# A recurrence kernel's start: the first four units' scaled operands are made in place, with three orders changed around them

**Profile.** The page is one execution under the profiler, slowest core; times in us unless marked ns, Lnnn a source line. Parts: engine busy times, 40 slices in busy tenths (PEclk is TensorE's granted clock), DMA queues, the critical chain, the costliest instruction groups (busy, mean ns, idle before and its releaser), DMA issues.

```text
span 1584.8 us, 37837 instructions
## 1 busy us (share of the span) xinstructions
PE 1461.1 (92%) x15888; PEld 1276.6 (81%) x15888; DVE 829.0 (52%) x1457; ACT 399.1 (25%) x814; POOL 367.3 (23%) x313
## 2 busy tenths in 40 slices
PE   3378789999999999999969999999999999999998
PEld 2266668878878977977958889999999999999997
DVE  7979768777777876944113343233323332333233
ACT  1022333333333333333323221111111111111111
POOL 6121545333332332312325302010020202020000
PEclk9977899999999999999989999999999999999999
DMA  8454683165066054030030320001010101000011
GB/s 220 132 145 117 183 210 102 45 169 135 5 184 155 6 155 123 1 85 24 1 108 1 90 67 29 8 0 36 0 37 0 36 0 36 0 0 0 0 50 50
DMA packets 87671, 108.71 MB, mean 69 GB/s; under 512 B 13630, under 2 KB 66686, under 8 KB 87542
## 3 DMA queue, kind: packets, MB, share of 16 engines
q1 hardware_dynamic: 86190, 106.17, 24.9%
q10 hardware_dynamic: 1352, 0.66, 0.2%
HBM read 75.94 MB, written 30.84 MB: 67 GB/s over the span
## 4 chain that ended last, share of the span: by engine, by line
PE 81%; DVE 11%; DMA 2%; issue 1%; POOL 1%; ACT 1%; SPq 1%; POOLq 0%; DVEq 0%; ACTq 0%
PE banks L1575 22%; PE banks L1585 21%; PE banks L875 10%; PE banks L884 9%; PE banks L644 2%; DVE tmp L1136 2%; DVE ld L1133 2%; PE banks L759 2%; DVE nvmak L1193 2%; PE banks L724 2%; PE banks L707 2%; PE banks L716 1%; PE banks L737 1%; PE banks L763 1%; PE banks L617 1%
## 5 line engine op out<-in xcount | busy, mean ns | idle before, releaser
L1575 PE MATMUL banks<-x2t,u 128*128 (+1 forms) x1536 | 376.7, 392 | 0.0
L1585 PE MATMUL banks<-u,hid 128*128 128x320 f32 x2304 | 362.5, 309 | 0.0
L1585 PEld LDWEIGHTS banks<-u,hid 128*128 128x128 f32 x2304 | 349.9, 188 | 13.1 <-issue 0.9
L1679 DVE SCALAR_TENSOR_TENSOR hid<-banks,hid 128x512 fp32r<-128x512 f32 x192 | 132.8, 692 | 404.5 <-ACT hid L1665 404.5
L1575 PEld LDWEIGHTS banks<-x2t,u 128*128 128x128 f32 x1536 | 282.4, 188 | 52.7
L1665 ACT ACTIVATE hid<-banks 128x512 fp32r<-128x512 f32 x192 | 114.9, 598 | 564.8 <-PE banks L1575 564.8
L875 PE MATMUL banks<-xt,wi 128*128 128x512 f32 x768 | 195.4, 398 | 14.6 <-POOL xt L1362 13.6
L884 PE MATMUL banks<-wo,hid 128*128 128x320 f32 x1152 | 183.5, 310 | 2.0 <-POOL hid L1367 1.6
L884 PEld LDWEIGHTS banks<-wo,hid 128*128 128x128 f32 x1152 | 174.5, 188 | 10.8 <-POOL hid L1367 3.8
L875 PEld LDWEIGHTS banks<-xt,wi 128*128 128x128 f32 x768 | 141.1, 190 | 43.3 <-POOL xt L1362 13.9
L1367 POOL TENSOR_TENSOR hid<-shared,hid 128x512 fp32r<-128x512 f32 x96 | 124.4, 1296 | 210.6 <-ACT hid L1048 210.6
(11 more groups left out here) (117 smaller groups left out, 1513.9 us busy)
## 6 DMA issues: line engine op xcount, KB each, us to landing
scaled_operands<-made SPq DMA_DIRECT2D x79, 192.4 KB
kb<-scaled_operands SPq DMA_DIRECT2D x46, 192.0 KB
made<-kbaw SPq DMA_DIRECT2D x38, 192.0 KB
made<-kbaw SPq DMA_DIRECT2D x41, 144.0 KB
raw<-w SPq DMA_DIRECT2D x8, 640.0 KB, 5.8
lam<-scaled_operands SPq DMA_DIRECT2D x46, 96.8 KB
at<-scaled_operands SPq DMA_DIRECT2D x46, 96.0 KB
raw<-w SPq DMA_DIRECT2D x8, 512.0 KB, 4.0
```

Source lines behind the costliest of these rows:

```text
L1575: mm = pe.matmul(self.p_up[f][:], self.u1[:, par, w, f * 128:(f + 1) * 128], self.xt[:, bass.ds(n, 1), x, :].rearrange("p o t -> p (o t)") ...
L1585: mm = pe.matmul(self.p_dn[t][:, 0:D], self.hid[:, f, h, t * 128:(t + 1) * 128], self.u2[:, par, w, f, :], start=(f == 0 and i == 0), stop ...
L1679: dve.scalar_tensor_tensor(out=ex.hid[:, f, 1, :], in0=ex.p_up[f][:], scalar=0.0, in1=ex.hid[:, f, 0, :].bitcast(F32), op0=ALU.max, op1=AL ...
```

**Timings so far.**

| What | Value |
|---|---|
| Median of 3 runs | 1586.53 us (1586.33 to 1588.02) |
| Profiled execution | 1586.63 us |
| Its span | 1584.8 us |
| Mean granted TensorE clock | 0.978 |
| PE busy | 1461.1 us (92%) |
| DVE busy | 829.0 us (52%) |
| ACT busy | 399.1 us (25%) |
| POOL busy | 367.3 us (23%) |
| DMA moved | 108.71 MB |

**Task.**

```python
for t in range(S):                       # 32 heads at once, state is 40 x 40
    y[t] = rt @ state
    Sa = einsum('bhde,bhe->bhd', state, at)
    state = state * wt[..., None] - outer(Sa, bt) + outer(vt, kt)
x = y as (3072, 320)
h = x @ w_in;  x = (h - tanh(h)) @ w_out
for e in range(4):
    out += p[:, e:e+1] * (relu(x @ w1[e]) @ w2[e])
```

**Change tried.** Units 0 to 3 (DIRECT) are scaled from their raw buffers straight into kb, at and lam of pairs 0 and 1. They are neither stored nor fetched, and the waits for those transfers become waits for the scaling. The raw operands of units 7 to 10 are loaded as soon as the unit before in their buffer is scaled. ScalarE issues the loads of r and v of pair 0 after two of the constants' steps, not all twelve. TensorE takes the scores of pair 0 after four diagonals instead of six, and VectorE its masks after six and seven prepared units instead of eight and nine.

```diff
+DIRECT = 4
+def stored(i):
+    return 32 * sum(slot(k) == slot(i) for k in range(DIRECT, i + 1))
+def fetched(p):
+    return 32 * (p // 2)
+    def made_kb(i):
+        return kb[:, i // 2, i % 2, :, :, :] if i < DIRECT else parts(i)[1]
+    def made_a(i):
+        return at[:, i // 2, i % 2, :, :] if i < DIRECT else parts(i)[2]
+    def made_lam(i):
+        return lam[:, i // 2, i % 2, :, :] if i < DIRECT else parts(i)[3]
@@ SyncE: load_raw
             if j is not None:
-                sp.wait_ge(op_stored[slot(j)], 32 * uses(j))
-                sp.wait_ge(lt_full, j + 1)
+                if j < DIRECT:
+                    sp.wait_ge(scaled, 2 * (j + 1))
+                else:
+                    sp.wait_ge(op_stored[slot(j)], stored(j))
+                    sp.wait_ge(lt_full, j + 1)
@@ SyncE: start
             for i in range(EARLY):
                 raw_parts(sp, i)
-            store_operands(0)
-            store_operands(1)
-            load_raw(7)
-            load_kb(0)
-            load_a(0)
-            for i in range(2, FIRST):
+            for i in range(EARLY, EARLY + DIRECT):
+                load_raw(i)
+            for i in range(DIRECT, FIRST):
                 store_operands(i)
-                if i < 6:
-                    load_raw(i + 6)
-                    if i == 3:
-                        load_decays(0)
-                elif i == 6:
-                    load_kb(1)
-                    load_a(1)
-                else:
-                    load_raw(i + 5)
+                if i == DIRECT + 1:
+                    load_raw(EARLY + DIRECT)
+                elif i >= EARLY:
+                    load_raw(i + RING)
@@ SyncE: pair
-                if p + 1 < NP:
+                if 0 < p < NP - 1:
                     load_decays(p + 1)
@@ TensorE: scores, start
-                pe.wait_ge(kb_in[p % 2], 32 * (p // 2 + 1))
-                pe.wait_ge(at_in[p % 2], 32 * (p // 2 + 1))
+                if 2 * p < DIRECT:
+                    pe.wait_ge(scaled, 2 * (2 * p + 2))
+                else:
+                    pe.wait_ge(kb_in[p % 2], fetched(p))
+                    pe.wait_ge(at_in[p % 2], fetched(p))
...
-            for i in range(6):
+            for i in range(4):
                 diagonal(i)
             scores(0, 0)
             natural(0, 0)
+            diagonal(4)
+            natural(0, 1)
+            scores(0, 1)
+            diagonal(5)
             diagonal(6)
-            natural(0, 1)
+            scores_low(0)
             diagonal(7)
-            scores(0, 1)
-            scores_low(0)
             for i in range(8, FIRST):
@@ ScalarE: start
-            act.wait_ge(set_p, SET_UP)
+            act.wait_ge(set_p, 2)
             load_r_parts(act, 0)
             load_v_parts(act, 0)
+            act.wait_ge(set_p, SET_UP)
             for i in range(4):
                 save_diagonal(i)
+            save_natural(0, 0)
+            save_diagonal(4)
+            save_natural(0, 1)
             load_v_natural_part(act, 0)
+            save_diagonal(5)
+            save_diagonal(6)
+            save_low(0)
             load_r_parts(act, 1)
...
@@ VectorE: start
+            dve.memset(lam[:, :, :, :, 0], 1.0).then_inc(set_v, 1)
+            dve.wait_ge(set_v, 4)
-            dve.wait_ge(set_v, 3)
-            for i in range(8):
+            for i in range(6):
                 prepare(i)
             dve.wait_ge(set_p, SET_UP)
             mask_scores(0, 0)
-            prepare(8)
+            prepare(6)
             mask_scores(0, 1)
+            prepare(7)
+            prepare(8)
+            save_low_rest(0)
             prepare(9)
-            save_low_rest(0)
             inverse_steps(0, INV_STEPS)
@@ GpSimd: scale, start
-            pool.tensor_tensor(out=kb_i..., in0=kb_i..., in1=w..., op=ALU.mult)
+            pool.tensor_tensor(out=made_kb(i)..., in0=kb_i..., in1=w..., op=ALU.mult)
-            pool.tensor_tensor(out=a_i, in0=a_i, in1=lam_i[:, :, 0:C], op=ALU.mult)
+            pool.tensor_tensor(out=made_a(i), in0=a_i, in1=lam_i[:, :, 0:C], op=ALU.mult)
...
-                if i < EARLY:
+                if i not in (5, 6, FIRST - 1):
                     pool.wait_ge(scanned, 2 * (i + 2))
                 scale(i)
```

More of the change, by code:

```diff
@@ L238, in parts @@
                 op[:, OP_LAM:OPW].rearrange("p (q t) -> p q t", q=2))
+    def made_kb(i):
[4 more added lines that the diff above has]
+        return lam[:, i // 2, i % 2, :, :] if i < DIRECT else parts(i)[3]
     def raw_parts(eng, i):
         to, a = raw_of(i), WW + OP_A
-        top, bottom = row_parts(before(i) is None)
+        top, bottom = row_parts(before(i) is not None)
         eng.dma_start(to[top, 0:a + 2 * C], kbaw[i, top, 0:a + 2 * C]).then_inc(raw_op_in[slot(i)], 16)
@@ L246, in raw_parts, with row_parts @@
         eng.dma_start(to[bottom, a:a + 2 * C], kbaw[i, bottom, a + 2 * C:a + 4 * C]).then_inc(raw_op_in[slot(i)], 16)
-    def row_parts(filled):
-        return slice(0, PR - ROWS if filled else ROWS), slice(PR - ROWS, PR)
+    def row_parts(again):
+        return slice(0, ROWS if again else PR - ROWS), slice(PR - ROWS, PR)
     def turned_input(p, which):
@@ L376, in store_operands @@
             sp.wait_ge(scaled, 2 * (i + 1))
-            for part in row_parts(i < 4):
+            for part in row_parts(True):
                 sp.dma_start(scratch[i, part, :], raw_of(i)[part, WW:MADE]).then_inc(op_stored[slot(i)], 16)
@@ L382, in both_units @@
             for i in (2 * p, 2 * p + 1):
-                sp.wait_ge(op_stored[slot(i)], 32 * uses(i))
+                sp.wait_ge(op_stored[slot(i)], stored(i))
             return scratch[2 * p:2 * p + 2, :, :].rearrange("j p w -> p j w")
@@ L391, in load_kb @@
                 sp.wait_ge(low_full, p - 1)
-            for part in row_parts(p < 2):
+            for part in row_parts(True):
                 sp.dma_start(kb[part, p % 2, :, :, :, :].rearrange("p j a q t -> p j (a q t)"), both[part, :, 0:OP_A])\
@@ L462, in raw_piece @@
                 last = LAST_RAW[piece_slot(i)]
-                sp.wait_ge(op_stored[slot(last)], 32 * uses(last))
+                sp.wait_ge(op_stored[slot(last)], stored(last))
                 sp.wait_ge(lt_full, last + 1)
@@ L584, in diagonal @@
         def diagonal(i):
-            _, b_made, a_made, _ = parts(i)
+            b_made, a_made = made_kb(i), made_a(i)
             o = diagonal_of(i)
@@ L992, in start @@
         def start():
-            act.wait_ge(set_p, SET_UP)
+            act.wait_ge(set_p, 2)
             load_r_parts(act, 0)
             load_v_parts(act, 0)
+            act.wait_ge(set_p, SET_UP)
             for i in range(4):
                 save_diagonal(i)
+            save_natural(0, 0)
+            save_diagonal(4)
+            save_natural(0, 1)
             load_v_natural_part(act, 0)
+            save_diagonal(5)
+            save_diagonal(6)
+            save_low(0)
             load_r_parts(act, 1)
[L1000 to L1007, removed]
+            for i in range(7, FIRST):
                 save_diagonal(i)
@@ L1083, in scan @@
         def scan(i, q):
-            w, _, _, lam_i = parts(i)
+            w, lam_i = parts(i)[0], made_lam(i)
             if q == 0:
@@ L1199, in save_result @@
             dve.wait_ge(y_full, p + 1)
-            dve.wait_ge(lam_in[p % 2], 32 * (p // 2 + 1))
+            if 2 * p < DIRECT:
+                dve.wait_ge(scanned, 2 * (2 * p + 2))
+            else:
+                dve.wait_ge(lam_in[p % 2], fetched(p))
             if p:
@@ L1217, in start @@
             mask_scores(0, 0)
+            prepare(6)
+            mask_scores(0, 1)
+            prepare(7)
             prepare(8)
-            mask_scores(0, 1)
+            save_low_rest(0)
             prepare(9)
-            save_low_rest(0)
             inverse_steps(0, INV_STEPS)
@@ L1317, in scale @@
         def scale(i):
-            w, kb_i, a_i, lam_i = parts(i)
+            w, kb_i, a_i, _ = parts(i)
+            lam_i = made_lam(i)
             pool.wait_ge(inverted, i + 1)
-            pool.tensor_tensor(out=kb_i.rearrange("p a q t -> p a (q t)"), in0=kb_i.rearrange("p a q t -> p a (q t)"),
+            pool.tensor_tensor(out=made_kb(i).rearrange("p a q t -> p a (q t)"), in0=kb_i.rearrange("p a q t -> p a (q t)"),
                                in1=w.rearrange("p q t -> p (q t)").unsqueeze(1).broadcast_to([PR, 2, 2 * C]),
                                op=ALU.mult).then_inc(scaled, 1)
-            pool.tensor_tensor(out=a_i, in0=a_i, in1=lam_i[:, :, 0:C], op=ALU.mult).then_inc(scaled, 1)
+            pool.tensor_tensor(out=made_a(i), in0=a_i, in1=lam_i[:, :, 0:C], op=ALU.mult).then_inc(scaled, 1)
             pool.drain()
@@ L1328, in decay_state @@
             pool.wait_ge(st_read, p + 1)
-            pool.wait_ge(lam_in[p % 2], 32 * (p // 2 + 1))
+            if 2 * p < DIRECT:
+                pool.wait_ge(scanned, 2 * (2 * p + 2))
+            else:
```

(1 more changed line is left out.)

**Estimate beforehand.** VectorE's program was taken to set the pace in the first 40 us: idle falling from 6.1 to about 1.5 us starts the inverse 4.5 us sooner, and the chain behind shifts whole. Forecast 1582.0 us, range 1579.5 to 1585.5.

**After the run.** About level: a run takes 0.27% less time than it did.

| | before | after |
|---|---|---|
| Median of 20 runs | 1587.58 us (1583.98 to 1596.25) | 1583.30 us (1580.21 to 1588.31) |
| Profiled execution | 1586.63 us | 1583.90 us |
| Its span | 1584.8 us | 1582.2 us |
| DMA moved | 108.71 MB | 105.29 MB |

The ratio is 0.9973, 95% interval 0.9965 to 0.9981: 4.3 us less, 3.0 to 5.6. L597 is now L612, L759 and L763 are L777 and L781, L787 is L805, L1088 and L1094 are L1108 and L1114, L1193 is L1213, L1120 is L1140.

What follows compares the result with a forecast made beforehand.

Steps and rivals of the forecast that it cites:

- the store and fetch of the first units' scaled operands lay on the path to the first scores: Head: store 9.83 us and fetch 4.02 us held the first scores until 27.70 us; cut, they finish near 20.4 us.
- VectorE's idle time would shrink from 6.1 to about 1.5 us: First 40 us: waits for unit 7's raw operands and two scores, 6.1 us in all, fall to about 1.5 us.
- the inverse would thus start near 35.1 us: End of the head: with less VectorE idle, the inverse starts near 35.1 us instead of 39.70.
- the sooner loads of r and v were only a cost: Head: the earlier r and v loads, 0.33 MB sharing busy DMA with raw operands, counted as something that can take gain back.
- r and v would hold raw operands up by at most 1.5 us: Head: 0.33 MB at 219 GB/s costs 1.5 us if all of it fell on VectorE.
- fewer transfers would give some tenths more, in later waits: Stretch with DMA 0.87 busy: removed stores and fetches may save a few tenths in later units' waits for raw operands.
- pairs 0 and 1 would shift whole: Behind the inverse's start: the chain of matmuls and VectorE through pairs 0 and 1 moves by the full 4.5 us.
- The strongest way to the other side: Head gain lost in the first MLP's weight loads plus 1.5 us of late raw operands: 1588 us; no separate chance given.
- the gain would be 4.5 us: Whole kernel: the inverse starts 4.5 us sooner and everything behind follows, giving 1582.0 us.

**Why the prediction was right, and which of its steps missed.**

The main cause: the change lets VectorE begin the first inverse 3.56 us sooner, at 36.14 instead of 39.70 us, and the end of the kernel follows that start. The start is sooner because the first scores no longer wait for a store and a fetch of their operands: they begin at 19.5 us instead of 27.7, and VectorE idles 1.25 us on the way instead of 6.14. That the end follows is shown by holding the start back: the changed kernel with two more reciprocals of 1.75 us ahead of the inverse began it at 39.65 us and measured 1.0004 of the kernel before (0.9992 to 1.0016), while the changed kernel measured 0.9973 (0.9965 to 0.9981). With ten more reciprocals the start moved by 17.94 us and the end by 17.8 us (14 to 22 by the two intervals).

- That the store and fetch of the first units' scaled operands lay on the path to the first scores, and with them VectorE's waits: right. With them put back, together with the old order of SyncE's transfers, and the new order of the engines and the sooner r and v kept, VectorE waited 7.72 us before its first mask, the inverse began at 43.12 us, and the kernel took 1.0021 of the time before.
- That VectorE's idle time would shrink from 6.1 to about 1.5 us: right, it was 0.45 + 0.29 us for scores and 0.26 + 0.25 us for raw operands, 1.25 us.
- That the inverse would thus start near 35.1 us: missed by a microsecond. (39.70 less 35.1 is 4.6 us, where the prediction has 4.5.) The sum held the first scan and the length of the work fixed. The scan began at 5.58 us instead of 4.68; in the six other kernels tried it began between 5.28 and 5.71 us, the one that loads r and v late among them (5.33 us), and so the 4.68 us was more likely an early execution than a property of the kernel before. Another 0.43 us went into work that took longer: two pairs of scans beside GpSimd's multiplications took 1.17 and 1.16 us instead of 0.73. The waits were 0.25 us shorter than forecast.
- That the sooner loads of r and v were only a cost: wrong, and the step with the most in it. With r and v loaded as late as before, the inverse began at 39.76 us, so the head's whole gain was gone (the kernel took 0.9987 of the time before, 0.9975 to 1.0000): the last piece of v landed at 23.38 us, 13.75 us after its issue, and VectorE waited 5.08 us for the first scores. The prediction looked at what the removed wait had been for and did not ask what would land next. Operands in place and sooner r and v are needed together; the third part, the new order of the engines, is worth only 0.40 us of the head (36.54 us with the old one).
- That r and v would hold raw operands up by at most 1.5 us: it was two waits, 0.51 us; with r and v loaded late neither is there.
- That fewer transfers would give some tenths more, in later waits: not seen. With the head start taken away and the lighter traffic kept, the ratio was 1.0004, but its interval (0.9992 to 1.0016) is too wide to exclude a few tenths.
- That pairs 0 and 1 would shift whole: wrong in the trace. From the first inverse to the second it took 72.45 us instead of 70.50, since the stretch at half clock lasted from 86.08 to 99.74 us instead of 88.78 to 99.02 and fell on more of pair 1's matmuls (15 of them took 1.90 instead of 1.02 us). The changed code is not slower there: the same code begun at 39.65 us needed 70.10 us with 6.84 us at half clock, and the old order, begun at 36.54 us, needed 72.85 us.
- The strongest way to the other side, late raw operands and a gain lost in the loads of the MLP's weights, did not come to pass; the start put off by 17.94 us passed through those loads almost whole.
- That the gain would be 4.5 us: 4.3 us by the medians. This closeness is in part luck: in the traces the head start was 3.56 us and not 4.5, 1.95 us of it went back, and a part of the change counted as a cost was needed for the gain.

What stays open: by these single traces the gain is 2.7 us (1586.63 to 1583.90), by the medians of 20 runs 4.3 us (3.0 to 5.6). The runs of one kernel lie 8 us apart, from 1580.21 to 1588.31 us, with mean clocks from 0.974 to 0.980, the slower ones mostly at the lower clock. So in most runs less may be given back than in the trace, or the trace of before was a good run; no run here separates the two. The kernel with two more reciprocals shows the same gap: its span is 0.3 us longer than the changed kernel's in the traces, but by the ratios, from 12 and 20 runs, it is 4.9 us slower (an estimate from both intervals: 2.6 to 7.2). The traces also differ behind the head. From the second inverse to the sixth, the two kernels that store and fetch the first operands needed 519.68 and 521.82 us, the six that scale them in place 515.34 to 519.09 us, and from there to the end all eight took 954.6 to 955.7 us. With one trace of each this can be chance; the ratio of the kernel with two more reciprocals leaves at most 1.3 us for such a gain. Nor is it settled whether r and v late leaves the kernel at the time before or up to 4 us under it (0.9975 to 1.0000).

That a clock of two levels is at work, the Trainium skill says too ("TensorE: Matmul & The Clock Gate", Part 1: The HAM clock gate): a gate lets half or all pulses through, by how busy the engine has been. The trace agrees: 1.90 against 1.02 us for the same 15 matmuls. On the loads it says ("DMA: Bandwidth & Descriptors", Issuing engines are not separate DMA queues) that transfers begun by different engines end up on the same 16 DMA engines and interleave. By that, issuing from ScalarE buys v no way past SyncE's raw operands; the trace agrees, with 13.75 us from issue to landing for the last of four pieces of 40 KB.

**What to carry to other kernels.**

When a slow operand is taken off a path, list everything else the first consumer waits for, with the moment each lands: the next one, hidden until now, sets the new start, and here it alone kept the consumer waiting 5.08 us. Reordering for the new path was worth little by itself (0.40 us here) and, with the sooner r and v, cost time where the old path stayed (3.3 us, 1.9 to 4.9). To test whether a head start is all that a change gives, put a known delay in its place and time that.

**What was not expected of the hardware.**

- A small transfer issued among large ones lands late: 40 KB of v needed 13.75 us when issued at 9.6 us behind seven units' raw operands. Issued by 6.0 us, v was there when the scores could begin, near 19.5 us.
- Issuing can stall the issuer: six copies from HBM to HBM held SyncE for 14.01 us, where two of its stores from SBUF to HBM took 0.78 us in the changed kernel. The one load issued right behind the six took SyncE 4.40 us.
- Scans of VectorE stretch beside GpSimd: 22.80 us in the changed kernel, 1.17 us for two scans and 0.88 us for GpSimd's multiplication beside them, which alone took 0.68 us. The Trainium skill names a cause ("SBUF — State Buffer", SBUF: two separate sides): VectorE with two inputs in SBUF and a GpSimd operation that reads SBUF lock a pair of ports against each other, and the one that starts second waits. The trace agrees where GpSimd began first: its multiplication at 27.07 us kept its 0.68 us, and two scans at 27.19 us took 1.16. At 22.80 us, begun within 0.01 us of each other, both took longer.
- Where a stretch of half clock falls, and how long it lasts, can hand back half of a head start: 1.95 of 3.56 us in the trace of the changed kernel. The second inverse came 72.45 and 72.85 us after the first in both kernels begun near 36 us, each with 13.66 us at half clock, and 70.09 to 70.79 us after it in the five begun at 39.65 us or later whose pairs ran without a further wait, with 6.7 to 10.2 us at half clock. There is one trace of each.
